# Experts' rows stored tile behind tile without holes, read in that order by the last stage

### What is the reference?

```python
# attention: 4 batches, 8 heads, 768 tokens, head size 64; chunks of 32 queries, each with its own
# keys, 16 to the left, 8 to the right and 8 memory keys; softmax; the output is x, 3072 x 512
e_idx = np.argmax(x @ w_gate + modality_bias[modality_id], axis=1)        # 8 experts
gate_w = softmax(logits)[arange(N), e_idx]
for e in range(E):
    mask = e_idx == e
    h = np.maximum(x[mask] @ w1[e], 0.0)                                  # 512 -> 1024
    out[mask] = gate_w[mask, None] * (h @ w2[e])                          # 1024 -> 512
h = out @ w_in                                                            # 512 -> 2048
P = a[0] + a[1] * h + a[2] * h * h + a[3] * h * h * h
Q = 1.0 + abs(b[0]) * abs(h) + abs(b[1]) * h * h
return (P / (Q + 1e-06)) @ w_out                                          # 2048 -> 512
```

### What does the change do?

Rows of one expert's tiles are stored in tile order at a start that a new table gives: 128 times the tile's number, less the empty rows of the experts before (`hole`), so that the next expert's first tile overwrites the empty rows at the end of the one before. Beside them each tile's token numbers are stored in tok_rows. Both stores are direct. Stage D reads y_rows in this order, and GpSimd scatters its output rows to the tokens' places by indirect DMA. As stage D's first group no longer needs all tiles, its four transposes stand in front of the two halves of the last tile's second product; the fillers are taken out, and the loads of w_out and of the tail of w_in stand behind the loads of the first rows. The buffers of stage D are laid out anew, with w_out's raw and low parts in two halves.

```diff
@@ SyncE @@
         sp.wait_ge(h_done, tiles * 2)
         settle(sp)
-        for j in range(2):
-            load_wout(j)
-
-        sp.wait_ge(y_done, tiles + 1)
-        settle(sp)
...
-        sp.wait_ge(y_stored, tiles * 16)
+        sp.wait_ge(y_stored, last_tile(sp, 1) * 32)
         settle(sp)
...
         load_x2_pair(0, range(TG))
+        for j in range(2):
+            load_wout(j)
+        sp.dma_start(win_tail_raw[:, :, :], ...).then_inc(win_tail_in, 16)
+        sp.wait_ge(y_done, tiles + 1)
+        settle(sp)
         for j in range(2, 4):
             load_wout(j)
-        sp.dma_start(win_tail_raw[:, :, :], ...).then_inc(win_tail_in, 16)
+        sp.wait_ge(y_stored, tiles * 32)
+        settle(sp)
         load_x2_pair(1, range(2))
-        (store_out and its calls)
+        for n in range(N // P):
+            sp.dma_start(out_tok[:, n:n + 1], tok_rows[n * P:(n + 1) * P, :]).then_inc(tok_in, 16)
@@ GpSimd @@
-        def scatter(u):
+        def store_y(u):
             if not isinstance(u, int) or u >= 1:
-                pool.wait_ge(y_stored, 16 * u)
+                pool.wait_ge(y_stored, 32 * u)
                 settle(pool)
             nc.gpsimd.tensor_copy(sidx[:, :], idx[:, bass.ds(u, 1)]).then_inc(sidx_done, 1)
+            at = pool.value_load(start_tab[0:1, bass.ds(u, 1)], min_val=0, max_val=N)
             pool.wait_ge(sidx_done, u + 1)
+            settle(pool)
+            pool.dma_start(tok_rows[bass.ds(at, P), :], sidx[:, :]).then_inc(y_stored, 16)
             pool.wait_ge(y_out, u + 1)
             settle(pool)
-            pool.indirect_dma_start(y_rows, bass.IndirectOffsetOnAxis(sidx[:, 0:1], 0), y_sb[:, :], None,
-                                    bounds_check=N - 1, oob_is_err=False).then_inc(y_stored, 16)
+            pool.dma_start(y_rows[bass.ds(at, P), :], y_sb[:, :]).then_inc(y_stored, 16)
...
-        split_wout(0)
-        scatter(last_u)
-        for f in range(1, ahead):
+        store_y(last_u)
+        pool.wait_ge(y_done, tiles + 1)
+        settle(pool)
+        for f in range(ahead):
             split_wout(f)
...
+        pool.wait_ge(tok_in, 16 * (N // P))
+        for g in range(NG):
+            for t in range(TG):
+                pool.wait_ge(*row_out(g, t))
+                pool.indirect_dma_start(out, bass.IndirectOffsetOnAxis(out_tok[:, g * TG + t:g * TG + t + 1], 0), out_sb[:, t, :], None,
+                                        bounds_check=N - 1, oob_is_err=False).then_inc(out_stored[t], 16)
+            for t in range(TG):
+                pool.wait_ge(out_stored[t], 16 * (g + 1))
+            pool.sem_inc(out_free, 1)
@@ VectorE @@
+        V.scalar_tensor_tensor(hole[:, :], ntile[0:1, :], float(P), cnt[0:1, :], ALU.mult, ALU.subtract)
...
         V.tensor_tensor(coef[:, 6:8], coef[:, 4:6], coef[:, 6:8], ALU.max)
+        shape = [1, TCOLS, E]
+        link(V.tensor_tensor(order_tri[:, :, :], at_order[:, :, :], by_e(hole[:, :]), ALU.mult))
+        V.tensor_scalar(bumped_f[:, :], const("iota_tile", 1), float(SOON), bump[:, 0:1], ALU.is_ge, ALU.mult)
+        link(V.tensor_reduce(hole_q[:, :], order_tri[:, :, :], AX.X, ALU.add))
+        link(V.tensor_tensor(cmp_u[:, :, :], row(tend[0:1, :], shape, False), row(const("iota_tile", 1), shape, True), ALU.is_le))
+        link(V.tensor_tensor(cmp_u[:, :, :], cmp_u[:, :, :], row(hole_q[:, :], shape, False), ALU.mult))
+        link(V.tensor_reduce(start_f[:, :], cmp_u[:, :, :], AX.X, ALU.add))
+        link(V.tensor_tensor(start_f[:, :], start_f[:, :], bumped_f[:, :], ALU.add))
+        link(V.scalar_tensor_tensor(start_f[:, :], const("iota_tile", 1), float(P), start_f[:, :], ALU.mult, ALU.subtract))
+        V.tensor_copy(start_tab[:, :], start_f[:, :]).then_inc(start_tab_done, 1)
         V.tensor_copy(split_tab[:, :], split_f[:, :]).then_inc(split_tab_done, 1)
...
-        y_evac(last_tile(dve))
-        dve.wait_ge(y_stored, tiles * 16)
-        dve.wait_ge(y_done, tiles + 1)
...
         for t in range(TG):
             x2T_lo_evac(t, 0, t)
+        y_evac(last_tile(dve))
@@ TensorE @@
         run_tiles(pe, 2, 0, tiles, tile_step)
-        for part in range(2):
-            expert_down(last_u, *weights_of_last, part)
-        pe.wait_ge(y_out, tiles)
-        settle(pe)
-        pe.wait_ge(win_split, 2 * DC * (WA // WPIECE))
-        products_of_win(WARM_ROWS[0])
...
-        for t in range(TG):
-            x2_tile(0, t)
-        products_of_win(WARM_ROWS[1])
+        for part in range(2):
+            for t in range(part * TG // 2, (part + 1) * TG // 2):
+                x2_tile(0, t)
+            expert_down(last_u, *weights_of_last, part)
+        pe.wait_ge(win_split, 2 * DC * (WA // WPIECE))
         for f in range(LAG):
+            if f == 1:
+                pe.wait_ge(y_out, tiles)
+                settle(pe)
             up(f, f, 0, 0)
```

More of the change, by code:

```diff
@@ L138, in attention_moe_rational @@
     x_rows = nc.dram_tensor("x_rows", [N, D], F32).ap()
-    y_rows = nc.dram_tensor("y_rows", [N, D], F32).ap()
+    y_rows = nc.dram_tensor("y_rows", [N + P, D], F32).ap()
+    tok_rows = nc.dram_tensor("tok_rows", [N + P, 1], I32).ap()
     gate_rows = nc.dram_tensor("gate_rows", [N, 1], F32).ap()
@@ L157, in attention_moe_rational @@
     split_tab = sb("split_tab", [1, TCOLS], I32)
+    start_tab = sb("start_tab", [1, TCOLS], I32)
+    out_tok = sb("out_tok", [P, N // P], I32)
     idx = sb("idx", [P, TCOLS], I32)
@@ L276, in attention_moe_rational @@
     split_f = sbb("split_f", [1, TCOLS])
+    hole = sbb("hole", [1, E])
+    hole_q = sbb("hole_q", [1, E])
+    start_f = sbb("start_f", [1, TCOLS])
+    bumped_f = sbb("bumped_f", [1, TCOLS])
     fill_up(st_b, "pad_b3")
@@ L310, in sbd @@
         return sb(name, shape, dt, st_d)
+    x2T_hi = sbd("x2T_hi", [P, 2, DC, G], F32R)
+    x2T_lo = sbd("x2T_lo", [P, 2, DC, G], F32R)
+    wout_raws, wout_los = [], []
+    with ExitStack() as st_raw:
+        wout_raws.append(sb("wout_raw_a", [P, FD // 2, D], F32, st_raw))
+    wout_los.append(sbd("wout_lo_a", [P, FD // 2, D], F32R))
+    x2_raw = sbd("x2_raw", [P, 2, D])
+    out_sb = sbd("out_sb", [P, TG, D])
+    with ExitStack() as st_raw:
+        win_tail_raw = sb("win_tail_raw", [P, DC, D2 - WA], F32, st_raw)
+    win_tail_lo = sbd("win_tail_lo", [P, DC, D2 - WA], F32R)
     wout_hi = sbd("wout_hi", [P, FD, D], F32R)
     with ExitStack() as st_raw:
[L315 to L318, removed]
+        wout_raws.append(sb("wout_raw_b", [P, FD // 2, D], F32, st_raw))
+    wout_los.append(sbd("wout_lo_b", [P, FD // 2, D], F32R))
     win_tail_hi = sbd("win_tail_hi", [P, DC, D2 - WA], F32R)
-    x2_raw = sbd("x2_raw", [P, 2, D])
-    x2T_hi = sbd("x2T_hi", [P, 2, DC, G], F32R)
-    x2T_lo = sbd("x2T_lo", [P, 2, DC, G], F32R)
     num = sbd("num", [P, SLOTS, G])
@@ L327, in attention_moe_rational @@
     gT_lo = sbd("gT_lo", [P, GS, G], F32R)
-    out_sb = sbd("out_sb", [P, TG, D])
     st_d.close()
@@ L372, in attention_moe_rational @@
     wout_split = sem("wout_split")
+    tok_in, out_free = sem("tok_in"), sem("out_free")
     x2_in, x2_first = [sem("x2_in0"), sem("x2_in1")], [sem("x2_first0"), sem("x2_first1")]
+    start_tab_done = sem("start_tab_done")
     x2T_done, x2T_hi_out, x2T_lo_out = sem("x2T_done"), sem("x2T_hi_out"), sem("x2T_lo_out")
@@ L398, in x2T_bank @@
     def x2T_bank(n, t):
-        return DH_ + t % 2 if isinstance(n, int) and 2 <= n < TG else DT + t % 2
+        return CH + t % 2 if isinstance(n, int) and 2 <= n < TG else DT + t % 2
     def h_bank(n, f):
@@ L573, in load_wout @@
             fs = slice(j * quarter, (j + 1) * quarter)
-            sp.dma_start(wout_raw[:, fs, :], wout_v[:, fs, :]).then_inc(wout_in[j], 16)
+            sp.dma_start(wout_raws[j // 2][:, j % 2 * quarter:(j % 2 + 1) * quarter, :], wout_v[:, fs, :]).then_inc(wout_in[j], 16)
         sp.wait_ge(h_done, tiles * 2)
-        settle(sp)
-        for j in range(2):
-            load_wout(j)
-        sp.wait_ge(y_done, tiles + 1)
         settle(sp)
@@ L600, in _ @@
         load_x2_pair(0, range(TG))
+        for j in range(2):
+            load_wout(j)
+        sp.dma_start(win_tail_raw[:, :, :], w_in.rearrange("(c p) f -> p c f", p=P)[:, :, WA:D2]).then_inc(win_tail_in, 16)
+        sp.wait_ge(y_done, tiles + 1)
+        settle(sp)
         for j in range(2, 4):
             load_wout(j)
-        sp.dma_start(win_tail_raw[:, :, :], w_in.rearrange("(c p) f -> p c f", p=P)[:, :, WA:D2]).then_inc(win_tail_in, 16)
+        sp.wait_ge(y_stored, tiles * 32)
+        settle(sp)
         load_x2_pair(1, range(2))
[L606 to L609, removed]
+        for n in range(N // P):
+            sp.dma_start(out_tok[:, n:n + 1], tok_rows[n * P:(n + 1) * P, :]).then_inc(tok_in, 16)
         with sp.Fori(0, NG - 2) as g:
@@ L613, in _ @@
             load_x2_pair(g + 2, range(2))
-            for t in range(TG):
-                store_out(g, t)
         load_x2_pair(NG - 1, range(2, TG))
-        for g in range(NG - 2, NG):
```

(54 more changed lines are left out.)

### What does the profiler show before the change?

One profiled execution on the slowest core, in us unless ns is written; L12 is line 12 of the kernel. 1 busy time (PEld: TensorE's weight loads), 2 busy tenths in 40 slices (PEclk: granted clock), 3 DMA queues, 4 the chain that ended last, 5 costly groups with the idle time before them and its releaser, 6 DMA issues.

```text
span 1047.7 us, 19418 instructions
## 1 busy us (share of the span) xinstructions
PE 1022.5 (98%) x5787; PEld 855.5 (82%) x5788; DVE 720.7 (69%) x1177; ACT 587.0 (56%) x1111; POOL 229.9 (22%) x351
## 2 busy tenths in 40 slices
PE   8999999899999999998899999999999999999998
PEld 5989887688888888887678888888888888888886
DVE  5889977532222422233599989888888988988886
ACT  5888872332222522232576676676667667667664
POOL 4454793133322233223245100000000000000000
PEclk9999998899999999999999999999999999999999
DMA  7787861511114211233410020011002001000101
GB/s 233 255 259 238 274 207 29 191 50 40 42 40 164 68 47 43 85 145 99 162 41 2 1 70 10 0 50 30 0 0 75 5 0 60 0 0 0 41 1 41
DMA packets 36635, 81.08 MB, mean 77 GB/s; under 512 B 6286, under 2 KB 7022, under 8 KB 36592
## 3 DMA queue, kind: packets, MB, share of 16 engines
q1 hardware_dynamic: 30496, 64.26, 18.5%
q0 software_dynamic: 6096, 16.27, 4.9%
HBM read 62.41 MB, written 19.41 MB: 78 GB/s over the span
## 4 chain that ended last, share of the span: by engine, by line
PE 87%; DVE 7%; issue 2%; ACT 1%; DMA 1%; DVEq 0%; SPq 0%; POOLq 0%; POOL 0%; ACTq 0%
PE ps L1652 8%; PE ps L1654 8%; PE ps L1653 8%; PE ps L1638 8%; PE ps L1640 8%; PE ps L1639 8%; PE ps L1525 4%; PE ps L1527 4%; PE ps L1526 4%; PE ps L1548 4%; PE ps L1550 4%; PE ps L1549 4%; PE ps L1419 3%; PE ps L1535 2%; PE ps L1398 1%
## 5 line engine op out<-in xcount | busy, mean ns | idle before, releaser
L1652 PE MATMUL ps<-wout_hi,gT_hi 128*128 128x512 f32 x384 | 151.4, 394 | 2.1 <-DVE gT_lo L1321 2.1
L1654 PE MATMUL ps<-wout_hi,gT_lo 128*128 128x512 f32 x384 | 149.7, 390 | 0.0
L1653 PE MATMUL ps<-wout_lo,gT_hi 128*128 128x512 f32 x384 | 149.6, 389 | 0.0
L940 ACT ACTIVATE den<-ps 128x512 f32<-128x512 f32 x96 | 57.4, 598 | 158.9 <-PE ps L1640 158.9
L1638 PE MATMUL ps<-x2T_hi,win_hi 128*128 (+1 forms) x336 | 130.9, 390 | 0.9 <-DVE num L1300 0.9
L1640 PE MATMUL ps<-x2T_hi,win_lo 128*128 (+1 forms) x336 | 130.8, 389 | 0.0
L1639 PE MATMUL ps<-x2T_lo,win_hi 128*128 (+1 forms) x336 | 130.7, 389 | 0.0
L1294 DVE TENSOR_TENSOR num<-num,ps 128x512 f32<-128x512 f32 x96 | 65.9, 686 | 44.2 <-ACT num L941 44.0
L1104 DVE TENSOR_TENSOR xT_lo<-ps,xT_hi 128x512 fp32r<-128x512 f32 x27 | 18.7, 691 | 110.0 <-ACT xT_hi L854 108.4
L898 ACT ACTIVATE h_sb<-ps 128x512 f32<-128x512 f32 x52 | 31.0, 597 | 110.6 <-PE ps L1527 105.4
L840 ACT ACTIVATE probs<-masked,negmax 96x128 f32<-96x128 f32 x256 | 80.2, 393 | 17.7 <-DVE negmax L1018 17.0
(11 more groups left out here) (217 smaller groups left out, 2230.9 us busy)
## 6 DMA issues: line engine op xcount, KB each, us to landing
w_raw<-moe_w SPq DMA_DIRECT2D x32, 512.0 KB, 5.9
qk_in<-qk SPq DMA_DIRECT2D x32, 448.0 KB, 5.6
v_in<-v SPq DMA_DIRECT2D x32, 260.0 KB, 4.6
x_rows<-x_sb SPq DMA_DIRECT2D x32, 192.0 KB, 2.7
out<-out_sb SPq DMA_DIRECT2D x24, 256.0 KB, 2.1
x_raw<-y_rows SPq DMA_DIRECT2D x22, 256.0 KB, 2.7
wout_raw<-moe_w_out SPq DMA_DIRECT2D x4, 1024.0 KB, 7.9
win_raw<-moe_w_in POOLq DMA_DIRECT2D x16, 224.0 KB, 5.0
```

What stands on the lines that cost most here:

```text
L1652: mm(bank, gT_hi[:, gs, tok], wout_hi[:, f, :], start=f == 0, stop=False, skip_group_check=True)
L1653: mm(bank, gT_hi[:, gs, tok], wout_lo[:, f, :], start=False, stop=False, skip_group_check=True)
L1654: last = mm(bank, gT_lo[:, gs, tok], wout_hi[:, f, :], start=False, stop=f == FD - 1, skip_group_check=True)
```

### How long did it take before?

| | before |
|---|---|
| median of 3 runs | 1049.77 us |
| the profiled execution | 1049.48 us |
| its span | 1047.7 us |
| mean granted clock of TensorE | 0.992 |
| TensorE busy | 1022.5 us (98%) |
| VectorE busy | 720.7 us (69%) |
| ScalarE busy | 587.0 us (56%) |
| GpSimd busy | 229.9 us (22%) |
| chain that ended last, on TensorE | 87% |
| chain that ended last, on VectorE | 7% |

### What did the forecast say?

TensorE, busy for 98% of the span, was taken to bound the kernel. Hand-over -2.4, tables +2.7 and end +4 summed to about +4 us; leaning slightly lower, it predicted 1053 us, range 1049.3 to 1056.5.

### Faster or slower?

The kernel now needs 0.65% more time.

The changed kernel takes 1056.9 us (median of 14 runs, 1051.83 to 1062.86); the kernel before, run beside it, took 1049.68 us (1047.72 to 1051.3). The ratio is 1.0065, 95% interval 1.0051 to 1.0079: 0.65% slower. The single runs of the changed kernel spread over 11 us, those of before over 3.6 us. The profiled execution took 1057.05 us, with a span of 1055.2 us where before it was 1047.7.

A forecast was written before the change was run, and what follows sets the result against it.

The forecast's parts named there:

- the hand-over: Between the last expert tile and the last stage: up starts 5.2 us earlier, less 2.8 us for the clock; net 2.4 gained.
- the tables: VectorE's chain that TensorE waits for: about ten small added operations, with gaps 2.7 us, all on the path.
- the end: Behind the last copy: GpSimd issues four indirect stores one behind the other instead of four direct ones; adds about 4 us.
- The per-tile stores, the token rows and the splits of w_out have slack: Stores of each tile's rows and token numbers, and w_out's split loads: claimed to have slack, no time added to the sum.
- The clock: At the hand-over: with fillers gone, about 7.5 us of idleness leaves TensorE's clock at its lower level, costing about 2.8 us.

### Why was the prediction wrong?

The prediction was 1053 us, range 1049.3 to 1056.5, with slower at 0.60; measured were 1056.9 us against 1049.68. The direction was right, and the time lies just outside the range.

**The main cause** of the slower kernel is the end of the program. Storing the output by indirect DMA from GpSimd lengthened the stretch behind TensorE's last product from 3.32 to 9.17 us: 5.8 of the 7.5 us by which the profiled spans differ. With only the last group's four tiles stored directly by SyncE again the stretch was 3.25 us, and the kernel took 1048.16 us, 0.17% under the kernel before, where the full change stands 0.65% above it.

The terms of the prediction add up to +4.3 us: -2.4 at the hand-over, +2.7 at the tables, +4 at the end. The spans differ by 7.5. Of the missing 3.2 us the end has 1.8, the hand-over 0.5, the last stage 0.6 and the stretch up to the hand-over 0.3.

**The end, mis-sized, is the step that failed.** The prediction put it at "about 4 us", and it measured 5.8: four serial issues, each 1.07 us and some 0.8 us ahead of it, so that the last starts at 1049.5. The last did start at 1049.31, though by another sum: 1.28 us from issue to issue, not 1.9, in a kernel whose last product ends 1.6 us later than before. It landed 2.7 us later, 4.8 us behind the last landing of before. What was missing is a DRAIN of 2.69 us on GpSimd, the entry that closes its program: from the last landing to the end of the span it is 3.1 us now and was 0.5, which with the 4.8 us, less the 1.6 by which the last product ends later, makes up the 5.8. The span ended 0.23 us behind it, and it began only when GpSimd's last store had landed; before, it ran at 603.95 us for 7.84 us beside the last stage. With the token stores out it was 8.57 us long and wholly on the path, and the stretch behind the last product 15.05 us. The prediction could have asked what GpSimd still has to do once it is the last engine; no row that it read showed it as a cost.

**The hand-over, near in the sum by luck and wrong in its parts.** The new order puts transposes of the last stage's first rows between the two halves of the last tile's product; forecast was a net gain of 2.4 us, measured 1.9. The prediction let these rows wait for the store of the last tile but one. That was wrong: they wait for the store of the tile two before the last, since the loads' wait counts `tiles - 2` stores. Before, that store was issued at 479.30 us, ten microseconds ahead of the one the prediction took (489.14), and TensorE's idle stretch should have been about 1 us: with the token stores out it was 1.13 us, the clock stayed up, and the hand-over took 11.46 us instead of 21.31. In the change TensorE stood idle for 4.5 and 3.1 us because of what the prediction dismissed, the token stores. That its first transposes began at 494.50 us, where the prediction had about 494.5, is chance: an earlier store was awaited, and its last signal was late by the token store.

**"The per-tile stores, the token rows and the splits of w_out have slack"** is the step that failed worst in kind. In issue time GpSimd has slack. But each token store writes 128 pieces of 4 bytes to DRAM. At the hand-over the last of the signals that it shares with the y store came 10.1 us behind its issue and 9.4 behind the y store's, where a y store alone took 2.3; and the gate load issued behind them, with signals of its own, took 8.0 us instead of 2.5. Added alone to the kernel before, those stores took it from 1050.25 to 1061.88 us. In the changed kernel they cost 9.85 us of hand-over (21.31 against 11.46), and 6.8 us in the pair with the last group stored directly (18.30 against 11.49), where the median fell from 1048.16 to 1040.27 us. That hid that the new order is worth 11.8 us at the hand-over (11.46 against the 23.25 of before). The Trainium skill, page "DMA: Bandwidth & Descriptors", section "Specifications", states that transfers below 512 bytes make the DMA engine read, modify and write; the late signals of the token stores, about 10 us, would fit it, but no run here shows that mechanism itself or where the threshold lies. The size of the pieces alone is not the price: the gate loads move 128 pieces of 4 bytes too, from DRAM to SBUF, and take 2.5 us without token stores.

The spread of single runs, 11 us in the change, stays open. With the token stores out it was 4.3 us, but with them in and the last group stored directly it was 3.9 us.

**The clock.** Forecast was that TensorE's granted clock drops to its lower level behind the idle stretch, for about 6 us, worth 2.8 us. It dropped twice, behind the idle stretches of 4.5 and 3.1 us, each time for some 3.4 us, with a mean grant of 0.57 in the windows of 4 us around them. With the token stores out the stretch was 1.13 us, and the clock stayed up. This was right as a mechanism; the total at the lower level, 6.8 us, is close to the forecast one. The Trainium skill, page "TensorE: Matmul & The Clock Gate", section "Part 1: The HAM clock gate", gives these two levels, 1.2 and 2.4 GHz, for an idle and a busy engine, and the trace agrees: the clock granted here is half or all of full speed at any time.

**The tables.** Forecast was that ten added operations on VectorE's tables cost 2.7 us; TensorE's wait went from 4.60 to 7.2 us, and the tile step around it grew by 2.7 us. Right.

**What was not forecast.** In the loop over the tiles 1.7 us went: one tile step of the changed kernel took 13.15 us instead of 12.25, and nearly all others 12.29. The step of 12.29 also shows in the kernel before with token stores, and 12.25 also in the change with the last group stored directly, so these 0.04 us a tile aren't put down to the change; why there are two values stays open. The one long step has a late gather beside it and was seen in one execution. The stage before the tables was 1.4 us shorter in the profiled execution, with nothing there changed but the layout; this too stays unexplained.

### What carries over to other kernels?

Look at which engine issues the last store of a program. On GpSimd the entry that closes the program cost nothing in the middle of the last stage and 2.7 to 8.6 us at the end, so the last group can go by another engine even where all the others stay.

A small store can have slack in issue time and none in its landing. Before adding one per tile, ask what is issued behind it and who waits for that, and whether its own signals stand in somebody's wait; 512 bytes in 128 pieces took longer to land here (10 us) than 256 KB in rows of 2 KB (2.3 us).

When a reordering gains less than its arithmetic says, take its bookkeeping out by itself: here the reordering was worth 11.8 us at its place, and its bookkeeping took 7 to 10 of them.

### What did the runs show of the hardware?

- GpSimd's DRAIN behind its last DMA took 7.84 us before, 2.69 after, 2.36 with the last group direct, 8.57 and 8.24 with the token stores out, and 8.73 in the kernel before with token stores. What sets its length stays open: with the token stores it was short in two kernels and long in one. Where it ended last, the span ended 0.23 us behind it (2 kernels).
- A token store and the y store issued within 5 us of it had their 32 signals spread over 6.5 to 9 us in most tiles of the changed kernel, and in most tiles the last of them came 9.4 to 10.9 us behind the token store's issue, whether the y store was issued 0.7 or 4.8 us behind it. Without the token store the 16 signals of a y store came within 0.2 us of each other in most tiles.
- Indirect stores on GpSimd issued back to back start 1.28 us apart (0.98 us each and 0.30 between). Behind a copy on the same engine the gap was 0.87 us.
